# First 192 columns of q and k ahead of the others at the start of attention

**Trace summary.** One profiled execution on the slowest core, in us unless ns is written; L12 is line 12 of the kernel. 1 busy time (PEld: TensorE's weight loads), 2 busy tenths in 40 slices (PEclk: granted clock), 3 DMA queues, 4 the chain that ended last, 5 costly groups with the idle time before them and its releaser, 6 DMA issues.

```text
span 787.8 us, 13736 instructions
## 1 busy us (share of the span) xinstructions
PE 769.2 (98%) x4662; PEld 589.0 (75%) x4662; DVE 516.1 (66%) x1135; ACT 365.2 (46%) x882; POOL 110.8 (14%) x255
## 2 busy tenths in 40 slices
PE   8999999998999999998999999999999999999998
PEld 4788888877333333338898999989888989989896
DVE  3667676774111111345999888888878888888886
ACT  4677777730101010441665555555454545545444
POOL 3555555511111021000000000000000000000000
PEclk9999999997999999999999999999999999999999
DMA  6666889712878176004001100010110001001001
GB/s 223 185 189 194 288 264 279 223 31 53 336 266 318 40 275 229 9 15 139 1 1 41 41 0 20 23 41 1 41 41 0 7 33 40 0 0 41 1 1 40
DMA packets 52763, 78.22 MB, mean 99 GB/s; under 512 B 24515, under 2 KB 25667, under 8 KB 52672
## 3 DMA queue, kind: packets, MB, share of 16 engines
q1 hardware_dynamic: 51088, 72.43, 27.9%
q0 software_dynamic: 1600, 4.85, 1.7%
HBM read 65.53 MB, written 12.56 MB: 99 GB/s over the span
## 4 chain that ended last, share of the span: by engine, by line
PE 89%; DVE 5%; ACT 2%; issue 2%; DMA 2%; SPq 1%; POOL 0%; DVEq 0%; ACTq 0%; POOLq 0%
PE ps_y L1392 16%; PE ps_xt L1375 12%; PE ps_ht L1375 12%; PE ps_y L1082 9%; PE ps_h L1064 9%; PE ps_h L1392 8%; PE ps_out_t L537 5%; PE ps_probs_t L520 4%; PE ps_scores L509 4%; PE ps_x L548 3%; PE ps_scores L495 2%; DVE h_sb L974 1%; PE ps_y L88 1%; PE ps_ht L1071 1%; PE ps_h L1361 1%
## 5 line engine op out<-in xcount | busy, mean ns | idle before, releaser
L1264 ACT ACTIVATE u_sb<-u_sb 128x384 f32<-128x384 f32 x96 | 50.6, 527 | 106.7 <-DVE u_sb L1312 106.7
L1268 ACT ACTIVATE r_sb<-n_sb,all_consts 128x384 f32<-128x384 f32 x96 | 59.2, 617 | 85.3 <-DVE n_sb L1328 85.3
L368 ACT ACTIVATE probs<-ps_scores,neg_max 128x256 f32<-128x256 f32 (+2 forms) x160 | 66.5, 426 | 30.0 <-DVE neg_max L409 30.0
L1392 PE MATMUL ps_y<-ffn_lo,g_hi 128*128 128x512 f32 x192 | 76.7, 399 | 0.0
L1392 PE MATMUL ps_y<-ffn_hi,g_lo 128*128 128x512 f32 x192 | 76.0, 396 | 0.0
L1392 PE MATMUL ps_y<-ffn_hi,g_hi 128*128 128x512 f32 x192 | 75.8, 395 | 0.0
L409 DVE TENSOR_REDUCE neg_max<-ps_scores 128x1 f32<-128x256 f32 (+2 forms) x160 | 48.7, 362 | 34.2 <-PE ps_scores L509 34.1
L1375 PE MATMUL ps_xt<-xt_hi,ffn_lo 128*128 128x384 f32 x192 | 66.9, 348 | 0.8 <-DVE xt_lo L1303 0.8
L1340 DVE SCALAR_TENSOR_TENSOR u_sb<-n_sb,r_sb 128x384 f32<-128x384 f32 x96 | 53.7, 560 | 19.0 <-ACT r_sb L1270 19.0
L1375 PE MATMUL ps_ht<-xt_hi,ffn_lo 128*128 128x384 f32 x192 | 66.1, 344 | 0.0
L1375 PE MATMUL ps_xt<-xt_hi,ffn_hi 128*128 128x384 f32 x192 | 65.5, 341 | 0.0
(11 more groups left out here) (173 smaller groups left out, 1638.3 us busy)
## 6 DMA issues: line engine op xcount, KB each, us to landing
experts_even<-in_w SPq DMA_DIRECT2D x8, 2048.0 KB, 11.1
w_sb<-in_w SPq DMA_DIRECT2D x8, 2048.0 KB, 11.6
ffn_raw<-in_w_ffn SPq DMA_DIRECT2D x16, 512.0 KB, 5.7
q_raw<-in_qT SPq DMA_DIRECT2D x16, 288.0 KB, 3.8
k_raw<-in_kT SPq DMA_DIRECT2D x16, 288.0 KB, 4.5
v_sb<-in_v SPq DMA_DIRECT2D x16, 256.0 KB, 2.7
tokens<-x_out SPq DMA_DIRECT2D x64, 64.0 KB, 3.8
x_sb<-tokens SPq DMA_DIRECT2D x5, 768.0 KB, 4.4
```

The costliest lines, as they stand in the source:

```text
L368: nc.scalar.activation(probs[0:n, r, h, 0:w], ps_scores[t.ring][0:n, h, 0:w], ACT.Exp, bias=neg_max[0:n, r, h:h + 1], scale=-1.0, accum_ou ...
L1264: nc.scalar.activation(u_sb[:, t.r], u_sb[:, t.r], ACT.Exp).then_inc(u_ready, 1)
L1268: nc.scalar.activation(r_sb[:, t.r], n_sb[:, t.f % NB], ACT.Ln, bias=cst["two"]).then_inc(ln_ready, 1)
L1392: m = nc.tensor.matmul(ps_o[i][:, :], a[:, t.r, P * i:P * i + P], ffn[b][:, at:at + D], start=(t.f == 0 and n == 0), stop=(t.f == FT - 1 a ...
```

**Starting point.**

| what | value |
|---|---|
| time, median of 3 | 786.31 us (786.19 to 787.09) |
| profiled execution: its time, its span | 789.58 us, 787.8 us |
| busy over the span | PE 769.2 us, DVE 516.1, ACT 365.2, POOL 110.8 |
| PE busy in 0 to 5, 5 to 10, 10 to 15, 15 to 20 us | 3.55, 5.00, 3.93, 4.60 us |
| share of the DMA engines in the same stretches | 0.61, 0.94, 0.96, 0.01 |
| PE busy in 20 to 40, 40 to 100, 100 to 165 us | 19.71, 60.00, 65.00 us |
| exps of ScalarE (L368), mean of one of 160 | 426 ns |

**Reference program.**

```python
def _attn_ref(q, k, v):
    B, H, S, D = q.shape
    window = 128
    scale = 1.0 / np.sqrt(D)
    scores = scale * np.matmul(q, k.transpose(0, 1, 3, 2))
    pos = np.arange(S)
    rel = pos[:, None] - pos[None, :]
    slopes = 2.0 ** (-8.0 * (np.arange(H, dtype=np.float32) + 1) / H)
    bias = slopes[:, None, None] * (-np.abs(rel).astype(np.float32))[None, :, :]
    mask = (rel >= 0) & (rel < window)
    scores = np.where(mask, scores + bias[None], -1000000000.0)
    scores = scores - np.max(scores, axis=-1, keepdims=True)
    attn = np.exp(scores)
    attn = attn / (np.sum(attn, axis=-1, keepdims=True) + 1e-09)
    return np.matmul(attn, v).astype(np.float32)

def reference(...):
    attn_out = _attn_ref(q, k, v)
    x = attn_out.transpose(0, 2, 1, 3).reshape(B * S, H * D)
    x = _moe_ref(x, ...)      # 8 experts, one per token, or none
    return _moe2_ref(x, ...)  # h = x @ w_in; (h * tanh(softplus(h))) @ w_out
```

**Modification.** For pair 0, the first 192 columns of q (queue of SyncE) and of k (queue of ScalarE) are transfers of their own, with a semaphore of their own, and the other 384 columns come behind. ScalarE scales and rounds the first columns of k; VectorE makes q's high and low part and k's low part for them. The remaining columns go the way of before, the low part of k after the minima of round 0. The constants are issued by ScalarE's queue, and the bias of head pair 0 is cast by ScalarE in place of GpSimd. The scaling of k of pair 1 moves behind the exps of round 0. WARM falls from 8 to 3.

```diff
@@ -40,7 +40,7 @@
 ROUNDS = GROUPS // 2
 LOADS = 2
 LOADS_V = 2
-WARM = 8
+WARM = 3
 FILL = 216
 
 ROW = D + 16
@@ -119,6 +119,7 @@
         return ctx.enter_context(nc.semaphore(name))
 
     HEAD = rows(0)
+    FIRST = keys(1)[1]
     RING_S = 2 * QT
 
     q_raw = sb("q_raw", [P, 2, S])
@@ -151,6 +152,12 @@
     ps_x = ps("ps_x")
 
     qk_loaded = [sem(f"qk_loaded{i}") for i in range(2)]
+    qk_first_loaded = sem("qk_first_loaded")
+    first_q_hi = sem("first_q_hi")
+    first_k_scaled = sem("first_k_scaled")
+    first_k_hi = sem("first_k_hi")
+    qk_first_ready = sem("qk_first_ready")
+    bias_first = sem("bias_first")
     bias_loaded = [sem(f"bias_loaded{hp}") for hp in range(HP)]
     v_loaded = [sem(f"v_loaded{i}") for i in range(2)]
     k_scaled = sem("k_scaled")
@@ -212,15 +219,20 @@
         first = [(0, HEAD, 0)] if i == 0 else [(i - 1, rows(i - 1), 0), (i, P, rows(i - 1))]
         return first
 
+    def heads_of(name, n):
+
+        return dram[name][n // HP, 2 * (n % HP):2 * (n % HP) + 2].rearrange("h d s -> (h d) s")
+
+    def columns_of(n):
+
+        return slice(0 if n else FIRST, S)
+
     @block.sync
     def _(sp):
         def load_qk(n):
 
-            slot = n % 2
-            b, hp = n // HP, n % HP
             for raw, name in ((q_raw, "qT"), (k_raw, "kT")):
-                sp.dma_start(raw[:, slot], dram[name][b, 2 * hp:2 * hp + 2].rearrange(
-                    "h d s -> (h d) s")).then_inc(qk_loaded[slot], 16)
+                sp.dma_start(raw[:, n % 2], heads_of(name, n)).then_inc(qk_loaded[n % 2], 16)
 
         def load_v(n):
             slot = n % 2
@@ -244,7 +256,8 @@
 
             loaded = cst["w1_loaded"][0] if i < 2 else cst["w2_loaded"][0]
             if i == 0:
-                sp.wait_ge(bias_ready, HP)
+                sp.wait_ge(bias_first, 1)
+                sp.wait_ge(bias_ready, HP - 1)
             sp.dma_start(*experts_01[i]).then_inc(loaded, 16)
 
         def store(n, i):
@@ -255,9 +268,9 @@
             sp.dma_start(dst[row0(i):row0(i) + rows(i)],
                          x_out[0:rows(i), slot * QT + i, :, 0:DH]).then_inc(x_stored[slot], 16)
 
-        load_qk(0)
-        sp.dma_start(cst["all"][:, :], dram["consts"]).then_inc(cst["loaded"], 16)
+        sp.dma_start(q_raw[:, 0, 0:FIRST], heads_of("qT", 0)[:, 0:FIRST]).then_inc(qk_first_loaded, 16)
         load_bias(0)
+        sp.dma_start(q_raw[:, 0, FIRST:S], heads_of("qT", 0)[:, FIRST:S]).then_inc(qk_loaded[0], 16)
         load_v(0)
         sp.dma_start(back_gate[:].rearrange("p a b -> p (a b)"), dram["back_gate"]).then_inc(gate_loaded, 16)
         load_qk(1)
@@ -295,7 +308,8 @@
             if n:
                 nc.gpsimd.tensor_copy(q_hi[:, slot], q_raw[:, slot]).then_inc(q_hi_ready, 1)
             pool.wait_ge(q_hi_ready, n + 1)
-            nc.gpsimd.tensor_tensor(q_lo[:, slot], q_raw[:, slot], q_hi[:, slot].bitcast(F32),
+            at = columns_of(n)
+            nc.gpsimd.tensor_tensor(q_lo[:, slot, at], q_raw[:, slot, at], q_hi[:, slot, at].bitcast(F32),
                                     ALU.subtract).then_inc(q_lo_ready, 1)
 
         def make_k(n):
@@ -326,7 +340,6 @@
         pool.wait_ge(cst["loaded"], 16)
         nc.gpsimd.tensor_copy(ident_r[:], ident).then_inc(ident_ready, 1)
         make_q(0)
-        make_bias(0)
         make_q(1)
         pool.wait_ge(k_lo_ready, 1)
         make_k(1)
@@ -352,9 +365,10 @@
             act.wait_ge(qk_loaded[slot], (n // 2 + 1) * (16 * LOADS))
             if n >= 2:
                 act.wait_ge(scores_ready, (n - 1) * QT)
-            nc.scalar.activation(k_raw[:, slot], k_raw[:, slot], ACT.Copy, scale=-SCALE).then_inc(k_scaled, 1)
+            raw = k_raw[:, slot, columns_of(n)]
+            nc.scalar.activation(raw, raw, ACT.Copy, scale=-SCALE).then_inc(k_scaled, 1)
             act.wait_ge(k_scaled, n + 1)
-            nc.scalar.activation(k_hi[:, slot], k_raw[:, slot], ACT.Copy).then_inc(k_hi_ready, 1)
+            nc.scalar.activation(k_hi[:, slot, columns_of(n)], raw, ACT.Copy).then_inc(k_hi_ready, 1)
 
         def exps(t):
             r, n = t.ring4, t.n
@@ -383,15 +397,26 @@
                 c = nc.scalar.activation(probs_t[:, r], src[:], ACT.Copy)
             c.then_inc(act_copied, 1)
 
+        act.dma_start(k_raw[:, 0, 0:FIRST], heads_of("kT", 0)[:, 0:FIRST]).then_inc(qk_first_loaded, 16)
+        act.dma_start(cst["all"][:, :], dram["consts"]).then_inc(cst["loaded"], 16)
+        act.dma_start(k_raw[:, 0, FIRST:S], heads_of("kT", 0)[:, FIRST:S]).then_inc(qk_loaded[0], 16)
         act.preload_act_table_set("natural_log_exp_and_others")
+        act.wait_ge(qk_first_loaded, 16 * LOADS)
+        first = k_raw[:, 0, 0:FIRST]
+        nc.scalar.activation(first, first, ACT.Copy, scale=-SCALE).then_inc(first_k_scaled, 1)
+        act.wait_ge(first_k_scaled, 1)
+        nc.scalar.activation(k_hi[:, 0, 0:FIRST], first, ACT.Copy).then_inc(first_k_hi, 1)
+        act.wait_ge(bias_loaded[0], 16)
+        nc.scalar.activation(bias_sb[:, 0], bias_raw[:, 0], ACT.Copy).then_inc(bias_first, 1)
         scale_k(0)
-        scale_k(1)
         for r in range(ROUNDS + 1):
             if r >= 1:
                 copy_probs_t(Stage(2 * r - 1))
             if r < ROUNDS:
                 for t in tiles_of(r):
                     exps(t)
+                if r == 0:
+                    scale_k(1)
                 for t in tiles_of(r):
                     if t.i == 0 and 1 <= t.pair < PAIRS - 1:
                         scale_k(t.pair + 1)
@@ -453,11 +478,23 @@
         nc.vector.memset(probs[:, 0], 1.0).then_inc(warm_ready, 1)
         nc.vector.memset(sums_eps[:], 1.0).then_inc(eps_set, 1)
         nc.vector.memset(gate_parts[HEAD:P].rearrange("p (b i) h e -> p b i (h e)", b=B)[:, :, 0], -1.0)
+        dve.wait_ge(qk_first_loaded, 16 * LOADS)
+        q0, k0 = q_raw[:, 0, 0:FIRST], k_raw[:, 0, 0:FIRST]
+        nc.vector.tensor_copy(q_hi[:, 0, 0:FIRST], q0).then_inc(first_q_hi, 1)
+        dve.wait_ge(first_q_hi, 1)
+        nc.vector.tensor_tensor(q_lo[:, 0, 0:FIRST], q0, q_hi[:, 0, 0:FIRST].bitcast(F32), ALU.subtract)
+        dve.wait_ge(first_k_hi, 1)
+        nc.vector.tensor_tensor(k_lo[:, 0, 0:FIRST], k0, k_hi[:, 0, 0:FIRST].bitcast(F32),
+                                ALU.subtract).then_inc(qk_first_ready, 1)
         dve.wait_ge(qk_loaded[0], 16 * LOADS)
-        nc.vector.tensor_copy(q_hi[:, 0], q_raw[:, 0]).then_inc(q_hi_ready, 1)
-
-        dve.wait_ge(k_hi_ready, 1)
-        nc.vector.tensor_tensor(k_lo[:, 0], k_raw[:, 0], k_hi[:, 0].bitcast(F32), ALU.subtract).then_inc(k_lo_ready, 1)
+        nc.vector.tensor_copy(q_hi[:, 0, FIRST:S], q_raw[:, 0, FIRST:S]).then_inc(q_hi_ready, 1)
+
+        def rest_of_k():
+
+            dve.wait_ge(k_hi_ready, 1)
+            nc.vector.tensor_tensor(k_lo[:, 0, FIRST:S], k_raw[:, 0, FIRST:S], k_hi[:, 0, FIRST:S].bitcast(F32),
+                                    ALU.subtract).then_inc(k_lo_ready, 1)
+
         def add_logits(b):
 
             tiles = slice(QT * b, QT * b + QT)
@@ -474,6 +511,8 @@
             if r < ROUNDS:
                 for t in tiles_of(r):
                     find_max(t)
+            if r == 0:
+                rest_of_k()
             if 1 <= r <= ROUNDS:
                 copy_out_t(r - 1)
             if r >= 2:
@@ -488,7 +527,7 @@
             n, w = t.n, keys(t.i)[1] - keys(t.i)[0]
             b0, b1 = bias_columns(t.i)
             if t.pair < HP and t.i == 0:
-                pe.wait_ge(bias_ready, t.hp + 1)
+                pe.wait_ge(*((bias_ready, t.hp) if t.hp else (bias_first, 1)))
             if t.k >= 2:
                 pe.wait_ge(probs_ready, 2 * t.k - 2)
             for h in range(2):
@@ -499,7 +538,9 @@
 
             s, n = t.slot, t.n
             lo, hi = keys(t.i)
-            if t.i == 0:
+            if t.k == 0:
+                pe.wait_ge(qk_first_ready, 1)
+            if t.i == (0 if t.pair else 2):
                 pe.wait_ge(q_lo_ready, t.pair + 1)
                 pe.wait_ge(k_lo_ready, t.pair + 1)
             q, k = slice(row0(t.i), row0(t.i) + n), slice(lo, hi)
```

**Predicted.** Attention's opening was taken as bound by waits through pair 1's k and GpSimd's work up to pair 1's bias: 13.97 + 0.5 + 0.4 + 0.6 to 1.0 us, saving 2.2 to 2.6 us. Forecast 784.0 us, range 782.9 to 785.5.

**Effect.** The edit hardly moved the run time (-0.48%).

The changed kernel takes 783.50 us (median of 11, 781.38 to 785.24) where the kernel before, timed beside it, takes 786.59 us (median of 11). The ratio is 0.9952 (95% interval 0.9941 to 0.9962): 0.48% less, or 3.8 us of 786.6. The ratio is taken over all runs; the two medians alone lie 3.1 us apart. The forecast was 2.3 us less, at most 3.4 us.

A forecast was written before the change was run, and what follows sets the result against it.

The forecast's parts named there:

- Where attention is bound: Opening of attention: round 0 starts some 3.8 us earlier, but the waits run through pair 1's k, landing at 10.39 us.
- The sum for attention: Bias of pair 1: 13.97 + 0.5 + 0.4 + 0.6 to 1.0 gives 15.5 to 15.9 us, saving 2.2 to 2.6 us.
- the rival: Near 11 us PE idles about 1.5 us, falls to 0.86 us a pass, gain lost: 788.0 us; slower given 0.05.
- Later stages shift whole: Behind pair 1's bias: PE works nearly without gaps to the router, and later stages move earlier whole; no further saving counted.

**Why the prediction was right in direction and too small.**

**The main cause.** The change saves 3.8 us where 2.3 us were forecast. The larger part is the start of attention, which is all that the forecast counted. The bias of pair 3 starts at 36.71 and 35.82 us in two traces of the changed kernel, at 38.02 and 38.84 us in two of the kernel before: 2.2 us by the means. A third trace of the same attention code, in the kernel with five matmuls added behind attention, has 35.92 us. The second part is not where the change acts. Five matmuls on ones fewer move all later instructions of PE, and a stall that made the second expert 1.14 us longer is gone.

**Where attention is bound (right for ScalarE).** The prediction said that not all of the early start counts, as the chain of waits runs into pair 1's k, which ScalarE scaled ahead of the first exps and which lands at about the same time with or without the change (ScalarE starts on it between 10.0 and 10.4 us in both traces of each kernel). With only the ones cut from eight to three the kernel took 787.17 us (ratio 1.0002, 0.9986 to 1.0017), and the bias of pair 3 came at 38.26 us: no gain. With the scaling of pair 1's k back ahead of the first exps, all the rest of the change in place, it took 786.65 us (0.9992, 0.9981 to 1.0004), the exps again at 11.82 us and the bias of pair 3 at 40.41 us: worse than before. With the ones back at eight and all the rest in place the bias of pair 3 came at 38.24 us, as before. The gain in attention needs the fewer ones and the later scaling together. In the first two of these kernels the stall of 1.14 us in the second expert, told of below, is gone too, and yet the whole time is that of the kernel before. The second lost it in attention. Where the first lost it is not shown by its one trace; both have the lowest mean granted clocks, 0.989 and 0.990 against 0.995.

What the split of the first 192 columns adds to those two is not shown, as no run leaves the transfers of pair 0 whole and keeps the rest. The traces say that it cannot be much. In the kernel before all of pair 0's k had landed by 4.4 us. In the changed kernel its remaining columns landed at 7.6 and 7.5 us, and ScalarE scaled and rounded them ahead of the first exps, which could start only at 8.64 and 8.48 us though the first row minima began at 7.94 and 7.77 us. With whole transfers and three matmuls on ones these minima began at 9.24 us, the bias still cast by GpSimd. An estimate from these rows is that the split lets the exps start less than 1 us earlier.

**The sum for attention (the number right, its path in part by luck).** It gave 2.2 to 2.6 us, with GpSimd's cast of pair 1's bias ending at 15.5 to 15.9 us. The cast ended at 15.69 us in one trace and at 15.88 us in the other, and in that other one PE started the bias right behind it, at 15.93 us, against 18.14 and 18.96 us before. But the sum ran from the end of GpSimd's splitting of pair 1, put at 13.97 us (it ended at 13.70 us in the first trace), plus the additions of epsilon. What held the cast is another wait: the last addition needs the sums of round 1's exps. In the second trace these ended at 14.91 us, 0.4 us later than the 14.5 us of the prediction, the addition began at 14.98 us and the cast at 15.26 us. The same rows set it in the kernel before:

```profile
16.46 0.67 ACT probs L368 x3
...
17.20 0.21 POOL sums_eps L318
```

So it is the earlier exps, and not a free GpSimd, that move the cast.

**The clock (named as the rival, and there, but smaller).** The prediction feared that PE would fall back to its lower level near 11 us and lose the whole gain, after a pause of 1.5 us. The pause came earlier and was shorter, 0.92 us ahead of 9.09 us in the first trace. PE does fall back: the granted clock is 0.56 from 10 to 15 us and 0.76 from 15 to 20 us in one trace, 0.75 and 1.00 in the other, where the kernel before has 1.00. The longer stretch, 6.8 against 3.4 us, cost 0.9 us more by pair 3, so the drop takes a part of the gain and not all of it. In the changed kernel PE was busy for 3.87 and 3.39 of the 5 us from 5 to 10 us, in the kernel before for all 5. Seven small matmuls in the gaps did not hold the level: it still fell, from 11 to 15 us. The longest stretch at the lower level in attention, 11 to 21 us, is that of the kernel with pair 1's k scaled first, in which PE had waited 3.93 us at one point.

**"Later stages shift whole" (wrong, the step that failed).** The prediction put what is saved behind attention at nothing. The router's table matmuls do follow pair 3's bias by 144.4 to 144.5 us in both kernels. But the second expert does not keep its length, and 1.14 us are saved there:

```profile
226.88 1.88 PE L1064 MATMUL ps_h<-w_sb,x_first 128*64 128x512 f32 x7
229.27 5.79 PE L1064 MATMUL ps_h<-w_sb,x_first 128*64 128x512 f32 x25 [0.51 <-issue]
```

These are PE's rows of the kernel before: seven passes, then a gap in which PE waits for nothing that the profile shows, then 25 passes. In the changed kernel the same 32 passes are one row:

```profile
224.36 7.04 PE L1105 MATMUL ps_h<-w_sb,x_first 128*64 128x512 f32 x32
```

From its start, the stretch to the next group of tokens takes 17.65 us before and 16.51 us after, in both traces of each. What decides it is the number of PE matmuls ahead. Three kernels have as many as the kernel before: itself (traced twice), the changed one with eight matmuls on ones, and the changed one with five matmuls more behind attention. All stall behind the seventh pass. The kernel with seven matmuls in PE's gaps has two more than that, four passes; it stalls behind the third, 7 - 4, and longer, 1.68 us instead of 0.51 us. The ones with five matmuls fewer should stall behind the 17th pass and do not stall at all: so the changed kernel, and so the kernel before with nothing but the ones cut (16.53 us for the stretch). In every stall the work goes on 2.4 to 2.7 us behind the first pass, which fits something that arrives at a fixed time after this part is entered: whoever comes to that place later than that finds it there. The profile of the kernel before lists a queue for instructions:

```profile
q8 instruction: 40, 0.66, 0.4%
```

that is 0.66 MB in 40 packets (a second such queue, q14, moves 0.29 MB in 35). The Trainium skill ("Runtime: NRT & Kernel Launch", section "Instruction fetch mechanics") says that an engine's sequencer fetches its code through a DMA queue of its own in blocks of 16 KiB, and that crossing a block is mostly hidden. The size of these packets agrees (0.66 MB / 40 = 16.5 KB). At this place the cost is not hidden: the stretch is 1.14 us longer, and 2.3 us with two matmuls more ahead.

The traces also hold the time of each packet of this queue. In the last 80 us of the program they start 25.4 us apart, with some 250 of PE's matmuls and weight loads between two of them and only 42 instructions of VectorE and about 25 of ScalarE, so the queue follows PE. At the second expert one packet starts between 0.1 us ahead of the first pass and 0.6 us behind it, in all ten traces; in the first trace of the kernel before it runs from 226.96 to 227.93 us, where the first pass is at 226.88 us and PE goes on at 229.27 us. In the five traces with a stall, PE goes on 1.26 to 1.43 us after the end of this packet, and no other packet of the queue begins in between. In the five without, the packet ends at most 1.8 us behind the first pass, and even 1.4 us more is ahead of the end of the 17th pass, 3.7 us behind it (32 passes take 7.04 us). So the stall moves with PE's matmuls ahead and ends at a fixed time after a block of instructions has arrived. Why another 1.3 us go by between its arrival and the next pass is not shown.

Put back by five matmuls at the end of attention, the stall costs its 1.14 us again: that kernel took 786.26 us (0.9987, 0.9973 to 1.0000), with 1.1 us more from the padding itself, which held up the router. These 1.14 us of what the change saves are thus luck of placement. The 0.43 us that the first expert takes longer are no second effect of placement: they are PE's wait for its gathered tokens, which stands only where PE came through the router fast.

**What stays open.** From the end of the experts to the first feed-forward matmul the changed kernel takes 10.51 and 10.34 us, the kernel before 11.52 and 11.34 us, because PE waits longer for the third load of its tokens:

```profile
365.37 0.33 PE L1412 MATMUL ps_h<-all_consts,x_sb 128*128 128x128 f32 x1 [1.52 <-DMA x_sb<-tokens]
```

is the row before, and after it is

```profile
360.71 0.33 PE L1453 MATMUL ps_h<-all_consts,x_sb 128*128 128x128 f32 x1 [0.48 <-DMA x_sb<-tokens]
```

The queue that issues the first transfers is not the cause: with all of them on SyncE's queue the stretch took 10.88 us; with five matmuls more behind attention it took 11.21 us. In kernels whose code for this part is the same it took 10.93 us (eight matmuls on ones again), 11.15 us (the ones alone cut), 10.55 us (PE's gaps filled) and 10.56 us (pair 1's k scaled first). These 1.0 us are seen but not explained, and they may be chance in part. Nor is it settled how much the clock at the router gives: its stretch was 12.54 and 11.52 us before, 10.93 and 10.24 us after, but 10.20 us with the ones alone cut, in a kernel that saves nothing. PE's matmuls on constants in it show the lower level at work, 22 passes in 7.13 us before

```profile
186.74 7.13 PE L88 MATMUL ps_y<-all_consts 128*128 128x216 f32 x22
```

and in 5.60 us after:

```profile
185.35 5.60 PE L88 MATMUL ps_y<-all_consts 128*128 128x216 f32 x22
```

By the traces, 2.2 us of attention, 1.1 us of the second expert and 1.0 us of that load add up to 4.3 us, beside 3.8 us timed, whose interval is 3.0 to 4.6 us.

**What to carry to other kernels.**

An early start is worth what the next late input lets through: find the transfer that the chain of waits names, and move the work on it behind the work that is ready, or the early start ends in a wait (787.17 us with only the ones cut, 786.65 us with the start early but pair 1's k scaled first, 783.50 us with both). When a change adds or removes instructions of the engine that bounds the kernel, compare the later stages piece by piece between the traces: here a stall of 1.14 us, 220 us behind the edit, came and went with the number of instructions ahead of it. And trace a kernel twice before a difference of 1 or 2 us is read from it, since the two first traces differed by 6.1 us and the timed runs by 3.8 us.

**What was unexpected of the hardware.**

- A stall of PE in the midst of 32 equal passes stands at a fixed place in its instruction stream: behind pass 7 (PE idle 0.51 to 0.63 us) in four traces of three kernels with the same count of instructions ahead, behind pass 3 (1.68 us) with four passes more, and nowhere with ten passes fewer. It ends 1.26 to 1.43 us after a 16 KB packet of the instruction queue that follows PE.
- The pace of PE and the level of its clock rise and fall at other times from one execution to the next, with the same instructions: the first bias matmuls of the unchanged kernel started at 9.68 us in one trace and at 11.02 us in the other, because more of the ones came 0.86 us a pass in place of 0.43 us (the granted clock of the profile reads 1.00 for both), and the stretch at the lower level at the router lasted 10.2 us in one and 6.8 us in the other.
- Seven short matmuls in PE's gaps did not keep the higher level (0.66 granted from 10 to 15 us, as against 0.56 and 0.75 in the two traces without them).
